# Attention stage: turned heads copied out of PSUM by ScalarE and multiplied with the reciprocals by GpSimd, scaling of a pair moved in front of it

**Trace summary.** One profiled execution on the slowest core, in us unless ns is written; L12 is line 12 of the kernel. 1 busy time (PEld: TensorE's weight loads), 2 busy tenths in 40 slices (PEclk: granted clock), 3 DMA queues, 4 the chain that ended last, 5 costly groups with the idle time before them and its releaser, 6 DMA issues.

```text
span 1024.6 us, 19397 instructions
## 1 busy us (share of the span) xinstructions
PE 962.3 (94%) x6596; PEld 844.7 (82%) x6597; DVE 666.5 (65%) x1230; ACT 516.4 (50%) x900; POOL 511.8 (50%) x376
## 2 busy tenths in 40 slices
PE   4899999999994998999998999999999999999995
PEld 3666666667663998999998999999999999999995
DVE  6888888888865233323335656788776888666662
ACT  5877778777862244544554443344344443433331
POOL 4435444443532605544337844656475665665433
PEclk9999999999996998999998999999999999999998
DMA  4132421422522434456655224111233122222201
GB/s 170 42 104 92 136 83 57 138 80 84 186 88 82 143 140 146 141 205 219 214 196 190 84 95 149 62 62 63 93 114 134 62 76 79 91 95 65 90 1 62
DMA packets 36242, 112.98 MB, mean 110 GB/s; under 512 B 6631, under 2 KB 20732, under 8 KB 32220
## 3 DMA queue, kind: packets, MB, share of 16 engines
q1 hardware_dynamic: 26172, 77.48, 22.0%
q0 software_dynamic: 4832, 28.71, 8.0%
q10 hardware_dynamic: 5184, 6.10, 1.7%
HBM read 97.56 MB, written 14.72 MB: 110 GB/s over the span
## 4 chain that ended last, share of the span: by engine, by line
PE 56%; POOL 3%; issue 3%; DMA 2%; DVE 1%; ACTq 1%; ACT 1%; SPq 0%; POOLq 0%; DVEq 0%
PE bank L1023 14%; PE bank L1025 14%; PE bank L1024 14%; PE bank L1177 5%; PE bank L1176 5%; PE bank L1178 5%; POOL weights_lo L1495 2%; PE bank L1092 1%; DMA weights_raw<-in_w 1%; DMA next_window_tokens<-ordered_tokens 1%; ACTq L953 1%; DVE weights_lo L1327 1%; POOL out L1595 0%; DMA chunk_raw<-in_w 0%; DMA rows<-token_rows,ordered_token 0%
## 5 line engine op out<-in xcount | busy, mean ns | idle before, releaser
L1023 PE MATMUL bank<-tile_hi,chunk_hi 128*128 128x384 f32 x504 | 171.1, 339 | 1.3 <-DVE a_sb L1392 0.7
L1025 PE MATMUL bank<-tile_hi,chunk_lo 128*128 128x384 f32 x504 | 170.6, 338 | 0.0
L1024 PE MATMUL bank<-tile_lo,chunk_hi 128*128 128x384 f32 x504 | 170.5, 338 | 0.0
L282 POOL TENSOR_TENSOR qk_lo<-raw_qk,qk_hi 128x704 fp32r<-128x704 f32 (+2 forms) x45 | 74.8, 1664 | 138.6 <-ACT qk_hi L514 138.6
L1351 DVE SCALAR_TENSOR_TENSOR h_lo<-bank,h_hi 128x270 fp32r<-128x270 f32 (+1 forms) x72 | 31.8, 453 | 151.3 <-ACT h_hi L1247 151.3
L493 ACT ACTIVATE exp<-scores,negmax_tau 128x576 f32<-128x576 f32 x144 | 103.3, 745 | 47.6 <-DVE negmax_tau L589 46.7
L589 DVE TENSOR_REDUCE negmax_tau<-scores 128x1 f32<-128x576 f32 x144 | 105.0, 755 | 21.8 <-PE scores L343 20.7
L1581 POOL TENSOR_TENSOR chunk_sums<-chunk_raw 128x512 f32<-128x512 f32 x36 | 64.6, 1795 | 93.7 <-DVE chunk_lo L1346 89.2
L609 DVE SCALAR_TENSOR_TENSOR probs<-scores,thresh,exp 128x576 f32<-128x576 f32 x128 | 100.0, 814 | 7.2 <-DVE thresh L596 3.1
L1276 ACT COPY product<-bank 128x384 f32<-128x384 f32 x72 | 34.6, 481 | 134.8 <-PE bank L1025 134.8
L1023 PEld LDWEIGHTS bank<-tile_hi,chunk_hi 128*128 128x128 f32 x504 | 94.5, 188 | 3.7 <-issue 1.0
(11 more groups left out here) (209 smaller groups left out, 2528.6 us busy)
## 6 DMA issues: line engine op xcount, KB each, us to landing
chunk_raw<-in_w SPq DMA_DIRECT2D x36, 768.0 KB, 4.3
weights_raw<-in_w SPq DMA_DIRECT2D x8, 2048.0 KB, 7.8
weights_raw<-in_w POOLq DMA_DIRECT2D x8, 2048.0 KB, 7.8
raw_qk<-in_qk SPq DMA_DIRECT2D x15, 1040.0 KB, 5.1
values<-in_vg SPq DMA_DIRECT2D x16, 392.0 KB, 3.1
tile_y<-ordered_yT SPq DMA_DIRECT2D x3, 1536.0 KB, 6.6
token_rows<-work SPq DMA_DIRECT2D x16, 256.0 KB, 2.6
ordered_yT<-y ACTq DMA_DIRECT2D x7, 540.0 KB
```

What stands on the lines that cost most here:

```text
L282: nc.gpsimd.tensor_tensor(lo[b][:, c0:c1], raw[b][:, c0:c1], hi[b][:, c0:c1].bitcast(F32), ALU.subtract).then_inc(s_split, 1)
L1023: nc.tensor.matmul(out, wh, ah, start=first, stop=False)
L1024: nc.tensor.matmul(out, wh, al, start=False, stop=False)
L1025: return nc.tensor.matmul(out, wl, ah, start=False, stop=last)
```

**Timings so far.**

| what | before |
|---|---|
| median of 3 runs | 1025.1 us (1022.53 to 1025.19) |
| the profiled execution's own time | 1026.25 us |
| its span | 1024.6 us |
| busy share of the span | PE 94%, DVE 65%, ACT 50%, POOL 50% |
| busy in 110 to 150 us, inside the attention stage (40 us) | PE 38.91, PEld 27.26, DVE 34.42, ACT 31.47, POOL 18.26 us |
| granted TensorE clock there, as a share of full speed | 1.00 |
| the longest waits of 70 to 270 us, in total | POOL for `hi` of ACT 104.4; ACT's exponentials for DVE's maxima 29.6; PEld's scores for DVE's masks 21.7 and 4.8; DVE's maxima for PE's scores 14.3; DVE's normalisation for the turned heads 5.6 us |

**Reference program.**

```python
def _attn_ref(q, k, v, tau):
    scale = 1.0 / np.sqrt(q.shape[-1])
    scores = scale * np.matmul(q, k.transpose(0, 1, 3, 2))
    thresh = np.max(scores, axis=-1, keepdims=True) - tau
    scores = np.where(scores >= thresh, scores, -1000000000.0)
    scores = scores - np.max(scores, axis=-1, keepdims=True)
    attn = np.exp(scores)
    attn = attn / (np.sum(attn, axis=-1, keepdims=True) + 1e-09)
    return np.matmul(attn, v)

def reference(...):
    x = _attn_ref(q, k, v, tau)      # (4, 8, 576, 64), then tokens x (heads * 64)
    x = _moe_ref(x, w_gate, w1, w2)  # gate logits x @ w_gate, one of 8 experts per token
    return _moe2_ref(x, w_a, w_b, w_out)
```

**Modification.** DVE no longer normalises the heads of a pair, except for the last two pairs. ACT copies each pair's turned heads, gate logits included, from the two PSUM banks into one of two new SBUF buffers (`take`, in steps 0 and 5), and PE's second transpose now waits for the first of those copies. POOL multiplies the copy with the reciprocals in two instructions for all nine units (`normalise` of POOL). `recip` has two buffers. On POOL the scaling of a pair stands in a function of its own and is issued earlier: that of the odd pair comes right behind the split of the even one, ahead of POOL's multiplication for the pair before; its load is issued earlier too.

```diff
--- before.py
+++ after.py
@@ -143,7 +143,8 @@
         negmax = buf("negmax_tau", [P, SLOT, 2])
         thresh = buf("thresh", [P, SLOT])
         rowsum = [buf(f"rowsum_eps{i}", [P, UNITS, 2]) for i in range(2)]
-        recip = buf("recip", [P, UNITS])
+        recip = [buf(f"recip{i}", [P, UNITS]) for i in range(2)]
+        turned = [buf(f"turned{i}", [P, UNITS, UW]) for i in range(2)]
         tau = buf("tau_sb", [P, 1])
         ident = consts[:, C_ID:C_ID + P]
 
@@ -179,7 +180,9 @@
         s_hev = sem("heads_copied")
         s_ht = sem("heads_transposed")
         s_rec = sem("recip_steps")
+        s_taken = sem("heads_taken")
         s_norm = sem("heads_normalised")
+        s_norm_end = sem("last_heads_normalised")
 
         def isfirst(t):
             return isinstance(t, int) and t == 0
@@ -243,7 +246,7 @@
 
                 def store_heads(t):
 
-                    sp.wait_ge(s_norm, 8 * (t + 1))
+                    sp.wait_ge(s_norm, 4 * (t + 2))
                     sp.sem_inc(s_sturn, 1)
                     store_rows(sp, x_tok, xr, s_xr, t)
 
@@ -252,20 +255,22 @@
                         sp.dma_start(raw[0][:, 0:Q1], io["qk"][0, :, 0:Q1]).then_inc(s_first[0], 16)
                         sp.dma_start(tau[:, :], io["tau"]).then_inc(s_tau, 16)
                         sp.dma_start(x_tok[:, 0:R_COLS], io["rules"]).then_inc(s_stage, 16)
-                    load_raw(2 * t + 1, 1)
+                        load_raw(1, 1)
                     load_values(2 * t, 0)
                     if isend(t):
                         sp.dma_start(w_raw[:, 0:8, :], io["w"][0, :, 0:8]).then_inc(s_raw1, 16)
                     else:
                         load_raw(2 * t + 2, 0)
                     load_values(2 * t + 1, 1)
+                    if not isend(t):
+                        load_raw(2 * t + 3, 1)
                     if not isfirst(t):
                         store_heads(t - 1)
                 run(sp, twin)
 
             @block.gpsimd
             def _(pool):
-                def split(p, b):
+                def scale(p, b):
                     if b == 0:
                         pool.wait_ge(s_qk[0], (p // 2) * 16)
                     else:
@@ -273,8 +278,9 @@
                     pool.sem_inc(s_turn, 1)
                     nc.gpsimd.tensor_scalar(raw[b][:, 0:KEYS], raw[b][:, 0:KEYS], SCALE, None,
                                             ALU.mult).then_inc(s_scaled, 1)
+
+                def split(p, b):
                     for n, (c0, c1) in enumerate(SPLITS):
-
                         if n == 0:
                             pool.wait_ge(s_scaled, p)
                         pool.wait_ge(s_hi, 3 * (p - 1) + n + 1)
@@ -282,8 +288,26 @@
                         nc.gpsimd.tensor_tensor(lo[b][:, c0:c1], raw[b][:, c0:c1], hi[b][:, c0:c1].bitcast(F32),
                                                 ALU.subtract).then_inc(s_split, 1)
 
+                def normalise(p, b):
+
+                    pool.wait_ge(s_taken, 2 * p + 2)
+                    pool.wait_ge(s_rec, 2 * p + 2)
+                    pool.sem_inc(s_turn, 1)
+                    x, y = p // H * (UNITS * ROW) + p % H * D, p * (UNITS * E)
+                    rows = x_tok[:, bass.ds(x, (UNITS - 1) * ROW + D)]
+                    rows = bass.AP(rows.tensor, rows.offset, [list(rows.ap[0]), [ROW, UNITS], [1, D]])
+                    factor = recip[b][:, :].unsqueeze(2)
+                    nc.gpsimd.tensor_tensor(rows, turned[b][:, :, 0:D], factor.broadcast_to([P, UNITS, D]),
+                                            ALU.mult).then_inc(s_norm, 1)
+                    nc.gpsimd.tensor_tensor(head_logits[:, bass.ds(y, UNITS * E)].rearrange("q (u e) -> q u e", e=E),
+                                            turned[b][:, :, D:UW], factor.broadcast_to([P, UNITS, E]),
+                                            ALU.mult).then_inc(s_norm, 1)
+
                 def add_logits(p):
-                    pool.wait_ge(s_norm, 4 * (p + 1))
+                    if isinstance(p, int) and p >= PAIRS - 2:
+                        pool.wait_ge(s_norm_end, 4 * (p - PAIRS + 3))
+                    else:
+                        pool.wait_ge(s_norm, 2 * p + 6)
                     at_least(pool, s_sum, p)
                     pool.sem_inc(s_turn, 1)
                     total = logits[:, bass.ds(p // H * (UNITS * E), UNITS * E)]
@@ -300,18 +324,24 @@
 
                 def twin(t):
                     if isfirst(t):
+                        pool.sem_inc(s_norm, 4)
                         nc.gpsimd.memset(logits[:, :], 0.0).then_inc(s_zero, 1)
                         pool.wait_ge(s_stage, 16)
                         nc.gpsimd.tensor_copy(rules[:, :], x_tok[:, 0:R_COLS]).then_inc(s_rules, 1)
+                        scale(1, 1)
                     split(2 * t + 1, 1)
                     if not isfirst(t):
                         pool.wait_ge(s_zero, 1)
+                        normalise(2 * t - 2, 0)
                         add_logits(2 * t - 2)
                     if not isend(t):
+                        scale(2 * t + 2, 0)
                         split(2 * t + 2, 0)
+                        scale(2 * t + 3, 1)
                     else:
                         pool.dma_start(w_raw[:, 8:16, :], io["w"][0, :, 8:16]).then_inc(s_raw2, 16)
                     if not isfirst(t):
+                        normalise(2 * t - 1, 1)
                         add_logits(2 * t - 1)
                     if isend(t):
                         early_split_lo()
@@ -357,7 +387,7 @@
                 def tail(p, b, c):
                     if c == 0:
 
-                        at_least(pe, s_norm, 4 * (p - 1))
+                        at_least(pe, s_taken, 2 * (p - 1))
                         at_least(pe, s_evt, 2 * p if b == 1 else 2 * p - 1)
                     nc.tensor.transpose(extra_ps[:, c * P:(c + 1) * P], probs[c][:, CH * P:CH * P + P],
                                         ident).then_inc(s_tt, 1)
@@ -462,7 +492,7 @@
                             products(t, s)
                         transpose(t, 2 * s)
                         if s in (0, 5) and not first:
-                            pe.wait_ge(s_norm, 4 * (p - 2 if s == 0 else p - 1) + 2)
+                            pe.wait_ge(s_taken, 2 * (p - 2 if s == 0 else p - 1) + 1)
                         transpose(t, 2 * s + 1)
                         if s <= 3:
                             tail(p, 0, s)
@@ -526,6 +556,13 @@
                     if j == 0:
                         at_least(act, s_ht, 2 * p)
                     nc.scalar.copy(heads[:, j * HALF:(j + 1) * HALF], pv_bank(p, j)[:, 0:HALF]).then_inc(s_hev, 1)
+
+                def take(p, b):
+                    act.wait_ge(s_norm, 2 * p + 2)
+                    for n, (bank, u0, u1) in enumerate(((main_bank(p), 0, 6), (extra_bank(p), 6, UNITS))):
+                        act.wait_ge(s_ht, 2 * p + n + 1)
+                        nc.scalar.copy(turned[b][:, u0:u1, :], bank[:, 0:(u1 - u0) * UW]
+                                       .rearrange("q (u c) -> q u c", c=UW)).then_inc(s_taken, 1)
 
                 def twin(t):
                     first, end = isfirst(t), isend(t)
@@ -549,6 +586,10 @@
                                 exp(t, g)
                             elif not end:
                                 exp(t + 1, g - 2 * UNITS)
+                        if s == 0 and not first:
+                            take(p - 2, 0)
+                        if s == 5 and not first:
+                            take(p - 1, 1)
                         copy(t, 2 * s)
                         if s == 0 and not first:
                             straddle_copy(p - 1, 1)
@@ -612,12 +653,12 @@
 
                 def reciprocal(p, b):
                     dve.wait_ge(s_probs, UNITS * (p + 1))
-                    at_least(dve, s_norm, 4 * p)
-                    nc.vector.tensor_reduce(recip[:, :], rowsum[b][:, :, :], AX.X, ALU.add).then_inc(s_rec, 1)
+                    dve.wait_ge(s_norm, 2 * p + 2)
+                    nc.vector.tensor_reduce(recip[b][:, :], rowsum[b][:, :, :], AX.X, ALU.add).then_inc(s_rec, 1)
                     dve.wait_ge(s_rec, 2 * p + 1)
-                    nc.vector.reciprocal(recip[:, :], recip[:, :]).then_inc(s_rec, 1)
-
-                def normalise(p):
+                    nc.vector.reciprocal(recip[b][:, :], recip[b][:, :]).then_inc(s_rec, 1)
+
+                def normalise(p, b):
                     dve.wait_ge(s_rec, 2 * p + 2)
                     x = p // H * (UNITS * ROW) + p % H * D
                     y = p * (UNITS * E)
@@ -625,17 +666,17 @@
                         dve.wait_ge(s_ht, 2 * p + n + 1)
                         k = u1 - u0
                         part = bank[:, 0:k * UW].rearrange("q (u c) -> q u c", c=UW)
-                        factor = recip[:, u0:u1].unsqueeze(2)
+                        factor = recip[b][:, u0:u1].unsqueeze(2)
                         if n == 0:
```

(12 more changed lines are left out.)

**Effect.** About level: a run takes 0.44% less time than it did.

The changed kernel takes 1020.61 us (median of 5 runs, 1019.02 to 1021.5) against 1025.19 us before in the same comparison: 4.58 us less, ratio 0.9956 with a 95% interval of 0.9943 to 0.997.

A forecast was written before the change was run, and what follows sets the result against it. In the attention stage PE and DVE were taken to bound each other, DVE pacing step 0 and PE step 5. Some 0.5 us plus 0.2 to 0.3 us, seven twins times 0.8 us, gave 1019.5 us, range 1013.5 to 1025.

The forecast's parts named there:

- The sum: Attention stage: seven twins times 0.8 us, about 5.5 us less, giving 1019.5 us, range 1013.5 to 1025.
- In step 0 it is DVE that sets the pace: Attention stage, step 0: without DVE's normalisation, PE's first score comes about 0.4 us earlier, the second 0.7, some 0.5 stay.
- the second transpose: Step 0: PE's second transpose waits for ACT's copy, which ends about when DVE's first part did, near 123.7.
- ACT's 0.85 us of copies give back some 0.2 us of the 0.7: Step 0: ACT spends about 0.85 us on copies, 0.74 us in idle time; some 0.5 of 0.7 us stay.
- In step 5 it is PE that sets the pace, and removing DVE's work buys 0.2 to 0.3 us: Step 5: PE runs without a gap; removal buys at most the second score's wait and a slightly earlier maximum, 0.2 to 0.3 us.
- POOL's new work is off the path: Before POOL's splits: multiplying 576 and 72 columns takes about 1.5 us a pair, less than its idle time there.
- The way to the other side: In 14 places copies delay ACT's exponentials and `hi` about 0.5 us, or POOL delays rest parts: 1032 us; slower 0.11.

**Why the prediction was right, and where its terms were off.**

The main cause of the measured 4.58 us: in step 0 of each twin DVE's normalisation stood in front of the mask that PE's next scores need. Without it the mask starts 2.53 us instead of 3.96 us into the step, and steps 0 and 1 take 4.21 and 3.73 us instead of 4.83 and 4.07 us. Two runs show it from both sides. With only the pairs of step 0 moved off DVE the kernel took 1020.02 us (ratio 0.9959). With all pairs moved but idle DVE work put in the old place, so that the mask again started 3.92 us into the step, it took 1025.05 us (ratio 1.0).

- **The sum: seven twins times 0.8 us, 1019.5 us forecast.** Measured 1020.61 us, inside the range of 1013.5 to 1025. Six twins gave 0.75 us each, the last gave 0.31 us, and the first twin ended 0.32 us late. That 0.75 came so near to 0.8 is in part luck, since two errors cancelled: I had 0.5 us from step 0's place, which gave 0.77 us (0.62 + 0.34 - 0.19), and 0.2 to 0.3 us from step 5's, which gave nothing.
- **In step 0 it is DVE that sets the pace.** Right in kind, mis-sized: I gave the first score 0.4 us and the second 0.7 us; it was 0.62 us and 0.86 us (the second score came 5.57 us into the step before and 4.71 us after), and 0.96 us by the end of step 1. The failed detail is the second transpose. I let it wait for ACT's copy about as long as for DVE. In the trace's fourth twin the copy ends 3.46 us into the step, 0.2 us sooner than I had it, and the eight weight loads run in 0.89 us without a gap. In the last twin the wait that I forecast is there: 0.37 us for the copy, and step 0 gains nothing (4.52 to 4.54 us) though its mask starts 0.87 us earlier (2.78 instead of 3.65 us into the step). That the 0.28 us wait mattered at all hangs on the mask: with DVE's time put back and the transposes free, PE waited 0.73 us for the mask instead, and step 0 was at 4.79 us.
- **ACT's 0.85 us of copies give back some 0.2 us of the 0.7.** The size was right by luck, the cause wrong. Something is given back, 0.19 us in step 2, but ACT's exponentials of step 1 start after 0.21 us of idle time waiting for DVE's maximum, so ACT was not late. PE got through step 1 faster while DVE's masks in it, behind two reciprocal instructions of 0.17 and 0.22 us, did not; PE's second score then waited 0.24 us. With the reciprocals moved one step later that wait was gone, and the first score of the step after waited longer: that step went from 3.52 to 3.66 us, and the kernel's ratio stayed at 0.9955.
- **In step 5 it is PE that sets the pace, and removing DVE's work buys 0.2 to 0.3 us.** The first half is right, the second is the term that failed: it bought nothing, 5.38 us before and 5.37 us after. I had taken the 0.5 us between the first and the second score for a wait; it is PE's own pace, the same 0.51 us after the change. DVE's earlier masks only lengthened its wait for the next scores, to 1.70 us. With only the pairs of step 5 moved the kernel took 1023.87 us (ratio 0.9997).
- **POOL's new work is off the path.** Right: 1.15 and 0.31 us a pair, against an estimate of 1.5 us, and its subtractions still waited for ACT. The Trainium skill, "GPSIMD Engine Reference", section "1. Specifications", lists no PSUM access for GpSimd, which is why the work could not move there without ACT's copy; no run here tried POOL on PSUM. Its new order and the earlier load alone gave 1023.96 us (ratio 0.9993, interval 0.9979 to 1.0007), so they are no part of the cause that the runs can resolve.
- **The way to the other side**, 0.5 us of delay in each of 14 places through ACT or POOL, came in 2 of the 14 places and smaller: PE waited 0.37 us for the copy in the last twin's step 0 and 0.17 us in the second's. Elsewhere ACT spends 0.87 us on a pair's copies without anyone waiting, in step 5 out of an idle time that was 1.96 us before.

The first twin's delay is not the work of the moved instructions, which only start in the second twin. Its step 1 took 3.79 us instead of 3.35 us in the changed kernel. The trace has PE's score matmuls of that step at 0.24 us for 288 columns, before at 0.13 us; two of them, first before and then after:

```profile
17.55 0.29 PE L343 MATMUL scores<-qk_lo,qk_hi 64*128 64x288 f32 x2
```

```profile
17.59 0.44 PE L373 MATMUL scores<-qk_lo,qk_hi 64*128 64x288 f32 x2
```

In step 0 of the first twin both kernels run at 0.24 us and from step 2 on both at 0.13 us, so the faster pace came about a step later in the changed kernel; the granted clock reads 1.00 all the while in both traces. Of the kernels with the new order, three more have the slow step 1 (3.79 us: with the new order alone, with the idle work, with the reciprocals moved) and two do not (3.31 us with only the pairs of step 0 moved, 3.38 us with only those of step 5). What sets the moment of the faster pace, no run shows; with one trace for each kernel it can as well be chance.

**What to carry to other kernels.**

Work taken off an engine that shares a loop with another is worth what the loop's waits say at that very place: the same four DVE instructions were worth nearly 1 us in one step, with the step behind it, and nothing in another, where PE had no gap. Look for the instruction that stands behind the removed one and ask who waits for it; then ask what the faster partner will meet next, since a part of the gain was lost again at a step where two short instructions stood before the next mask. And ask who waits for the new helper: where ACT's copy came 0.33 us later than elsewhere, PE waited for it and the step gained nothing. Half of this change, the pairs of step 0 alone, would have brought the same time.

**What was not expected of the hardware.**

POOL's multiplication of 576 columns took 1150 ns, 2.0 ns a column, where its subtraction of 864 columns took 2029 ns, 2.35 ns a column, and 72 columns took 309 ns. Its subtractions of 512, 704 and 864 columns (1273, 1686 and 2029 ns) lie on a line of 2.15 ns a column and 0.17 us; on that line the two multiplications would take 1.41 and 0.33 us, while they took 1.15 and 0.31. So scaling by the subtraction's time was close by luck: it left the fixed part out and took the multiplication for as slow. About 1.46 us more of POOL work for each pair left DVE's masks at 816 ns against 814 ns. Between 70 and 270 us, 17 masks ran for more than 0.4 us beside POOL's multiplications and took 815 ns in the mean, the 72 that did not overlap one 816 ns. The Trainium skill, "SBUF — State Buffer", section "SBUF: two separate sides", has DVE and GpSimd exclude each other on a shared port when DVE reads two SBUF inputs or runs in a 2-port mode. The masks take their scores from PSUM and, of their two tensors, only the exponentials from SBUF, and their unchanged time agrees with that.
